# Attention in nine query blocks: queries split earlier, weights split last, scores ahead of turned blocks

## The edit

VectorE makes the high part of the queries in two halves, behind the second and the fourth maximum, where it made it whole behind the seventh. GpSimd splits the weights behind both pairs' queries, where it split them between the second pair's keys and queries. The sums are inverted before they are turned: RINV is [128 x 9] per pair, turned by a matmul, and copied out of PSUM to TURNED. On TensorE the next pair's scores come before this pair's turned blocks in each group, and the inverses, the back and the front products each stand one group later. On SyncE's queue the write of the inverses comes before the load of values, and the read back after it.

```diff
--- before.py
+++ after.py
@@ -136,8 +136,9 @@
         o = R + 143360
         IDF = at("IDF", o, [P])
         IDR = at("IDR", o + 512, [P], F32R)
-        SUMG = at("SUMG", o + 1024, [P])
-        RINV = at("RINV", o + 1536, [P])
+        SUMG = at("SUMG", o + 1024, [2, 10])
+        RINV = at("RINV", o + 1120, [2, 10])
+        TURNED = at("TURNED", o + 1536, [P])
         MU = at("MU", o + 2048, [2, CD])
         OMU = at("OMU", o + 2080, [2, CD])
         NMAX = at("NMAX", o + 2112, [10])
@@ -158,7 +159,8 @@
         key_hi, key_scaled, key_lo = sem("key_hi"), sem("key_scaled"), sem("key_lo")
         first_key_hi, first_key_lo = sem("first_key_hi"), sem("first_key_lo")
         s_ready, max_done, exp_done = sem("s_ready"), sem("max_done"), sem("exp_done")
-        sums_turned, guard_done, rinv_done = sem("sums_turned"), sem("guard_done"), sem("rinv_done")
+        guard_done, rinv_done = sem("guard_done"), sem("rinv_done")
+        rinv_turned, rinv_kept = sem("rinv_turned"), sem("rinv_kept")
         inverse_out = sem("inverse_out")
         spread_in = [sem(f"spread_in{s}") for s in range(2)]
         t_ready, pt_ready, pv_done = sem("t_ready"), sem("pt_ready"), sem("pv_done")
@@ -245,15 +247,18 @@
                 sp.dma_start(VB[:, s, 0:4, :], v[pair, 0:4 * P, :].rearrange("(j p) d -> p j d", p=P)).then_inc(v_in[s], 16)
                 sp.dma_start(VB[0:HALF, s, 4, :], v[pair, 4 * P:S, :]).then_inc(v_in[s], 16)
 
-            def inverses(it, s):
+            def inverses_out(it, s):
 
 
                 pair = it * 2 + s
-                sp.wait_ge(rinv_done, pair + 1)
+                sp.wait_ge(rinv_kept, pair + 1)
                 sp.wait_ge(x_back_done, pair - 1 + XB_FREE)
                 sp.dma_start(inverse[s].rearrange("h (j q) -> j h q", q=BLOCK),
-                             RINV[0:NB, :].rearrange("p (h q) -> p h q", h=2)).then_inc(inverse_out, 16)
-                sp.wait_ge(inverse_out, pair * 16 + 16)
+                             TURNED[0:NB, :].rearrange("p (h q) -> p h q", h=2)).then_inc(inverse_out, 16)
+
+            def inverses_in(it, s):
+
+                sp.wait_ge(inverse_out, (it * 2 + s) * 16 + 16)
                 for h in range(2):
                     sp.dma_start(SPREAD[s][DH * h:DH * h + DH, :],
                                  inverse[s, h:h + 1, :].to_broadcast([DH, S])).then_inc(spread_in[s], 16)
@@ -276,21 +281,27 @@
             next_keys_queries(1, 0)
             with sp.Fori(1, PAIRS // 2 - 1) as it:
                 next_keys_queries(it, 1)
+                inverses_out(it - 1, 0)
                 values(it - 1, 1)
-                inverses(it - 1, 0)
+                inverses_in(it - 1, 0)
                 next_keys_queries(it + 1, 0)
+                inverses_out(it - 1, 1)
                 values(it, 0)
-                inverses(it - 1, 1)
+                inverses_in(it - 1, 1)
                 weights(it)
             next_keys_queries(PAIRS // 2 - 1, 1)
+            inverses_out(PAIRS // 2 - 2, 0)
             values(PAIRS // 2 - 2, 1)
-            inverses(PAIRS // 2 - 2, 0)
+            inverses_in(PAIRS // 2 - 2, 0)
+            inverses_out(PAIRS // 2 - 2, 1)
             values(PAIRS // 2 - 1, 0)
-            inverses(PAIRS // 2 - 2, 1)
+            inverses_in(PAIRS // 2 - 2, 1)
             weights(PAIRS // 2 - 1)
+            inverses_out(PAIRS // 2 - 1, 0)
             values(PAIRS // 2 - 1, 1)
-            for s in range(2):
-                inverses(PAIRS // 2 - 1, s)
+            inverses_in(PAIRS // 2 - 1, 0)
+            inverses_out(PAIRS // 2 - 1, 1)
+            inverses_in(PAIRS // 2 - 1, 1)
 
 
             sp.wait_ge(tok_zero, 2)
@@ -369,13 +380,13 @@
                                             IDF[:, :], is_transpose=True, start=True, stop=True)
                 last.then_inc(t_ready, 1)
 
-            def turn_sums(it, s):
+            def turn_inverses(it, s):
 
 
                 pair = it * 2 + s
-                pe.wait_ge(exp_done, pair * 9 + 9 + E_FREE)
+                pe.wait_ge(rinv_done, pair + 1)
                 pe.wait_ge(x_back_done, pair - 1 + XB_FREE)
-                nc.tensor.matmul(PS[0:NB, 7, 2 * P:3 * P], SUM[:, s, 0:NB], IDF[:, :], start=True, stop=True).then_inc(sums_turned, 1)
+                nc.tensor.matmul(PS[0:NB, 7, 2 * P:3 * P], RINV[:, s, 0:NB], IDF[:, :], start=True, stop=True).then_inc(rinv_turned, 1)
 
             def weigh_front(it, s):
 
@@ -409,15 +420,15 @@
             def step(it, s, before, more):
 
                 for g in range(8):
-                    turn(it, s, g)
                     for j in FOLLOWING[g] if more else ():
                         scores(*ahead(it, s, 1), j)
-                    if g == 1:
-                        turn_sums(it, s)
-                    if g == 2 and before:
-                        pe.wait_ge(guard_done, it * 2 + s + 1)
+                    turn(it, s, g)
+                    if g == 2:
+                        turn_inverses(it, s)
+                    if g == 3 and before:
+                        pe.wait_ge(rinv_kept, it * 2 + s + 1)
                         weigh_back(*before)
-                    if g == 4:
+                    if g == 5:
                         weigh_front(it, s)
 
             pe.sem_inc(t_ready, T_FREE)
@@ -554,13 +565,14 @@
 
                 return nc.vector.tensor_reduce(dst, src.unsqueeze(len(src.shape)), AX_X, ALU.max)
 
-            def queries_hi(it, s):
+            def queries_hi(it, s, part):
 
 
                 dve.wait_ge(q_in[s], it * 16 + 16)
                 if later(it):
                     dve.wait_ge(s_ready, (it * 2 + s) * 9 - 9)
-                alone(QH[:, s, :, :, :], QR[:, s, :, :, :]).then_inc(q_hi, 1)
+                js = slice(0, 4) if part == 0 else slice(4, NB)
+                alone(QH[:, s, js, :, :], QR[:, s, js, :, :]).then_inc(q_hi, 1)
 
             def maximum(it, s, j):
                 dve.wait_ge(s_ready, count(it, s, j) + 1)
@@ -571,12 +583,19 @@
             def inverse_sums(it, s):
 
                 n = it * 2 + s + 1
-                dve.wait_ge(sums_turned, n)
+                dve.wait_ge(exp_done, n * 9 + E_FREE)
+                nc.vector.tensor_scalar(SUMG[:, s, 0:9], SUM[:, s, 0:9], 1e-9, 0.0, ALU.add, ALU.add,
+                                        accum_out=SUMG[:, s, 9:10]).then_inc(guard_done, 1)
+                dve.wait_ge(guard_done, n)
+                nc.vector.reciprocal(RINV[:, s, 0:9], SUMG[:, s, 0:9]).then_inc(rinv_done, 1)
+
+            def keep_inverses(it, s):
+
+                n = it * 2 + s + 1
+                dve.wait_ge(rinv_turned, n)
                 if later(it) or s:
                     dve.wait_ge(inverse_out, n * 16 - 16)
-                nc.vector.tensor_scalar(SUMG[0:NB, :], PS[0:NB, 7, 2 * P:3 * P], 1e-9, None, ALU.add).then_inc(guard_done, 1)
-                dve.wait_ge(guard_done, n)
-                nc.vector.reciprocal(RINV[0:NB, :], SUMG[0:NB, :]).then_inc(rinv_done, 1)
+                nc.vector.tensor_copy(TURNED[0:NB, :], PS[0:NB, 7, 2 * P:3 * P]).then_inc(rinv_kept, 1)
 
             def place_of(it):
 
@@ -626,14 +645,16 @@
                 for j in range(NB):
                     if more:
                         maximum(*nxt, j)
-                    if j == 3:
+                    if casts and j in (1, 3):
+                        queries_hi(*then, j // 2)
+                    if j == 2:
                         inverse_sums(it, s)
-                    if j == 4 and before:
+                    if j == 3 and before:
                         keep_front(*before)
-                    if j == 5 and before:
+                    if j == 4:
+                        keep_inverses(it, s)
+                    if j == 6 and before:
                         keep_back(*before)
-                    if casts and j == 6:
-                        queries_hi(*then)
                 if s:
                     weights_hi(it)
 
@@ -649,15 +670,15 @@
             dve.wait_ge(first_key_hi, 1)
             nc.vector.scalar_tensor_tensor(out=KL[:, 0, :], in0=KR[:, 0, :], scalar=DH ** -0.5, in1=KH[:, 0, :].bitcast(F32),
                                            op0=ALU.mult, op1=ALU.subtract).then_inc(first_key_lo, 1)
-            dve.wait_ge(q_hi, 1)
+            dve.wait_ge(q_hi, 2)
             nc.vector.tensor_tensor(QL[:, 0, :, :, :], QR[:, 0, :, :, :], QH[:, 0, :, :, :].bitcast(F32),
                                     ALU.subtract).then_inc(q_lo, 1)
             dve.wait_ge(const_in, 16)
-            nc.vector.tensor_copy(IDR[:, :], IDF[:, :]).then_inc(const_ready, 1)
+            alone(IDR[:, :], IDF[:, :]).then_inc(const_ready, 1)
             for j in range(NB):
                 maximum(0, 0, j)
-                if j == 2:
-                    queries_hi(0, 1)
+                if j in (1, 3):
+                    queries_hi(0, 1, j // 2)
             dve.sem_inc(x_front_done, XF_FREE)
             dve.sem_inc(x_back_done, XB_FREE)
```

(6 more changed lines are left out.)

## The program it belongs to

```python
# q, k, v: (4, 8, 576, 64), float32
scores = scale * np.matmul(q, k.transpose(0, 1, 3, 2))
scores = np.where(block_i >= block_j, scores, -1e9)      # blocks of 64
scores = scores - np.max(scores, axis=-1, keepdims=True)
attn = np.exp(scores)
attn = attn / (np.sum(attn, axis=-1, keepdims=True) + 1e-09)
attn_out = np.matmul(attn, v)
# then: r * ((relu(xk @ w_k) ** 2) @ w_v), r = sigmoid(xr @ w_r),
# then: u = x + token mix of x; out = u + relu(u @ w_ch1) @ w_ch2
```

## Where the time went without the edit

| what | before |
|---|---|
| median time, 3 runs | 900.17 us (899.0 to 900.75) |
| profiled execution, its own time | 898.89 us |
| its span | 897.1 us |
| busy over the span | PE 820.3 us, PEld 748.8, DVE 368.3, ACT 266.6, POOL 265.3 |
| mean granted TensorE clock | 0.964 of full |
| busy in 120 to 160 us (of 40) | PE 31.69, DVE 21.32, ACT 23.06, POOL 21.92; granted clock 0.91 |
| busy in 280 to 320 us (of 40) | PE 40.00, DVE 20.38, ACT 12.37, POOL 16.03; granted clock 1.00 |

### One profiled run, no edit

The page is one execution under the profiler, slowest core; times in us unless marked ns, Lnnn a source line. Parts: engine busy times, 40 slices in busy tenths (PEclk is TensorE's granted clock), DMA queues, the critical chain, the costliest instruction groups (busy, mean ns, idle before and its releaser), DMA issues.

```text
span 897.1 us, 14088 instructions
## 1 busy us (share of the span) xinstructions
PE 820.3 (91%) x4848; PEld 748.8 (83%) x4848; DVE 368.3 (41%) x641; ACT 266.6 (30%) x661; POOL 265.3 (30%) x199
## 2 busy tenths in 40 slices
PE   6696696687669999999999999999999999999998
PEld 5575575566549898988989898899999999999998
DVE  6464464464466554454545726223131212222120
ACT  5554464464343322323232142121020201011010
POOL 4544536536235433343434578000000000000000
PEclk9888898798799999999999999999999999999999
DMA  6333333432112000000000330000000000000000
GB/s 221 106 120 108 126 102 98 132 122 66 56 41 80 1 0 0 0 0 0 0 0 0 140 141 1 0 0 1 36 0 0 35 0 35 0 35 0 35 0 35
DMA packets 25811, 41.99 MB, mean 47 GB/s; under 512 B 3649, under 2 KB 14657, under 8 KB 25793
## 3 DMA queue, kind: packets, MB, share of 16 engines
q1 hardware_dynamic: 25792, 41.77, 13.9%
HBM read 36.97 MB, written 4.79 MB: 47 GB/s over the span
## 4 chain that ended last, share of the span: by engine, by line
PE 78%; POOL 8%; issue 8%; DVE 4%; ACT 1%; DMA 0%; POOLq 0%; DVEq 0%; SPq 0%; ACTq 0%
PE PS L333 66%; PE PS L351 5%; POOL QL L931 4%; PE PS L368 3%; PE PS L404 2%; PE PS L390 1%; DVE XSL L728 1%; PE PS L503 1%; POOL KL L931 1%; POOL WV_LO L931 1%; POOL KR L942 1%; POOL KH L940 1%; DVE XSH L726 1%; DVE WKR_HI L622 0%; DMA QR<-in_qT 0%
## 5 line engine op out<-in xcount | busy, mean ns | idle before, releaser
L351 PE MATMUL PS<-KH,QH 128*128 128x288 f32 (+8 forms) x160 | 64.3, 402 | 62.8 <-POOL QL L931 54.6
L567 DVE TENSOR_REDUCE NMAX<-PS 128x1 f32<-128x64 f32 (+2 forms) x144 | 69.5, 485 | 118.8 <-PE PS L351 117.6
L925 ACT ACTIVATE HH<-PS 128x384 fp32r<-128x384 f32 x72 | 35.4, 492 | 239.1 <-PE PS L333 239.1
L333 PE MATMUL PS<-UH,C_HI 128*128 128x384 f32 x288 | 96.2, 334 | 0.0
L333 PE MATMUL PS<-UL,C_HI 128*128 128x384 f32 x288 | 96.2, 334 | 0.0
L333 PE MATMUL PS<-UH,C_LO 128*128 128x384 f32 x288 | 96.2, 334 | 0.0
L333 PE MATMUL PS<-HH,C_LO 128*128 128x384 f32 x288 | 96.2, 334 | 0.0
L333 PE MATMUL PS<-HH,C_HI 128*128 128x384 f32 x288 | 96.2, 334 | 0.0
L333 PE MATMUL PS<-HL,C_HI 128*128 128x384 f32 x288 | 96.2, 334 | 0.0
L835 ACT COPY PT<-PS 128x512 f32<-128x512 f32 (+3 forms) x128 | 62.9, 493 | 107.0 <-PE PS L368 106.3
L351 PEld LDWEIGHTS PS<-KH,QH 128*128 128x128 f32 x160 | 35.6, 222 | 66.8 <-issue 60.6
(11 more groups left out here) (104 smaller groups left out, 1810.7 us busy)
## 6 DMA issues: line engine op xcount, KB each, us to landing
QR<-in_qT SPq DMA_DIRECT2D x16, 576.0 KB, 4.3
C_RAW<-in_w_c SPq DMA_DIRECT2D x2, 3072.0 KB, 10.6
KR<-in_kT SPq DMA_DIRECT2D x16, 288.0 KB, 2.8
SPREAD<-inverse SPq DMA_DIRECT2D x32, 144.0 KB, 2.9
VB<-in_v SPq DMA_DIRECT2D x16, 256.0 KB, 2.6
out<-XU SPq DMA_DIRECT2D x5, 768.0 KB, 3.3
WKR_RAW<-in_w_kr SPq DMA_DIRECT2D x8, 384.0 KB, 3.6
WV_RAW<-in_w_v SPq DMA_DIRECT2D x8, 256.0 KB, 3.8
```

The source lines that it names most:

```text
L333: last = nc.tensor.matmul(o, a, b, start=start and i == 0, stop=stop and i == n - 1)
L351: last = nc.tensor.matmul(PS[:, bank + c, 0:hi - lo], q[:, s, j, :, :].rearrange("p h q -> p (h q)"), k[:, s, lo:hi], start=n == 0, stop=n ...
L567: nc.vector.tensor_reduce(NMAX[:, j:j + 1], scores_of(s, j), AX_X if width(j) <= 512 else mybir.AxisListType.XY, ALU.max, negate=True).the ...
L925: nc.scalar.activation(HH[:, f, :], PS[:, f % 3, 0:TILE], ACT.Relu).then_inc(h_hi, 1)
```

## A guess before measuring

The prediction took TensorE to be critical in attention, starved every second pair by GpSimd's QL. 900 us less 73 saved, plus 13 given back (11 in steps, 2 at the ends), made 840 us, 8 in 10 between 826 and 860.

## Measured

Change in run time: -4.1%.

| | before | after |
|---|---|---|
| median time | 900.25 us (899.0 to 900.75) | 863.15 us (862.42 to 864.49) |
| span of the profiled execution | 897.1 us | 860.6 us |
| mean granted TensorE clock | 0.964 | 0.992 |

The ratio is 0.9592, 95% interval 0.9575 to 0.9608: 37 us faster, where 60 us were forecast. The time lies 3 us above the upper end of the range, 860 us.

The account below looks back on a forecast made before the run.

Parts of the forecast that it names:

- the wait for QL would go, with the low clock after it: TensorE in attention: the 7.3 us wait for the queries' low part and 2.6 us of low clock go each period.
- The size of the gross gain: Attention on TensorE: 7.3 + 0.5 + 2.6 = 10.4 us saved a period of two pairs, 73 us over seven.
- The turned blocks behind the scores change no amount of work.: TensorE's order in attention: putting turned blocks behind scores leaves the amount of work unchanged; no cost was listed for it.
- The allowance for what comes back: Attention steps: little ScalarE slack and VectorE's new waits give back 0.8 us in each of 14 steps, 11 us.
- The waits of 0.5 us in the other steps: TensorE's step after the long wait: its wait of 0.5 us goes too, counted once in each of seven periods.
- The way to the other side: VectorE: a late query load holds seven maxima; 5.5 us in each of 14 steps, ending near 904 us; slower 0.04.

## Review

### Why the gain came, and why it was smaller than predicted

**The outcome.** The kernel went from 900.25 to 863.15 us, because the wait of 7.3 us for the queries' low part QL, once in every two steps of attention, is gone. A step is TensorE's work from one pair's first score chunk to the next pair's. The weights' split on GpSimd stood ahead of QL and itself waited for VectorE's last casts of the step. With nothing but those two calls swapped in the kernel before, the time was 836.46 us. The rest of the change gave 27 us of that back, 18 of them by the new order of scores and turned blocks on TensorE.

**The ladder.** Each row adds a part to the one above; the step is the mean of 13 steps of TensorE. The first row's step less its wait of 0.51 us for QL is 11.18 us of work, as long as an undisturbed step of the kernel before (11.2 us).

| parts in the kernel | time | step |
|---|---|---|
| weights last alone | 836.46 us | 11.69 us |
| and the queries' high part early, in halves | 840.78 us | 11.95 us |
| and inversion before turning, later products, SyncE's order | 845.28 us | 12.26 us |
| and scores ahead of the turned blocks: the whole change | 863.15 us | 13.30 us |

**That the wait for QL would go, with the low clock after it: right.** Before, the first score matmul waited 54.6 us for GpSimd's QL over attention; after, not at all. The clock went with it. Before, the stretch right behind such a wait ran at half the full clock (1.2 GHz), while the stretch of a step without it had 1.00; windows of the kernel before:

```profile
109.09:115.00 5.91, 5.91 (x26) 4.94 (x28) 2.54 (x7) 2.07 (x9) 3.54 (x3) 0.50 0.42 150
115.00:123.00 8.00, 7.99 (x65) 6.22 (x65) 4.65 (x10) 4.91 (x15) 2.30 (x1) 0.99 0.23 74
91.00:101.80 10.80, 10.80 (x88) 8.56 (x87) 6.97 (x15) 7.79 (x25) 3.16 (x3) 1.00 0.45 144
```

After, 40 to 200 us is at 1.00 throughout. The steps behind such a wait took 13.51 and 14.41 us by turns before, 2.3 us more on average than the 11.69 us of the same step, with the same wait of 0.5 us in it, once the swap had kept the clock up. The Trainium skill (page "TensorE: Matmul & The Clock Gate", section "HAM oscillation — how this bites in real kernels") describes the same loop for a wait for a DMA: a wait in each iteration returns the array to its low clock and the next work starts slow. This trace agrees for a wait for another engine, with 0.50 behind 7.29 us of idle time.

**The size of the gross gain: nearly right, but for the short waits.** 73 us were summed as seven periods of two steps, each with 7.3 us of long wait, 0.5 us of short wait and 2.6 us of low clock. The swap alone measured 64 us and kept a wait of 0.5 us in both steps of a period, 7 us over seven; that makes 71. The other 2 us are no more than what came of taking one period of 32.87 us for all: periods of 32.87 and 31.98 us alternate, (238.81 - 44.21) / 6 is 32.43 us on average, which is 3 us less over seven.

**The failing step: "The turned blocks behind the scores change no amount of work."** The prediction put the new order on TensorE at nothing, with this reason. It is true of the work, but the order decided what ScalarE waited for. With the turned blocks first again, the changed kernel took 845.28 us: the new order costs 17.9 us, 1.04 us in each of the 13 steps and the rest at their ends. In the kernel before it costs 22 us when put in alone. The mechanism has four links. The fifth chunk of scores (320 keys) needs the PSUM bank of the first chunk, so it waits for the first exponential; on ScalarE that exponential stands behind a copy; the copy waits for the second group's turned blocks; and the change puts those behind the third and fourth chunks, right ahead of the fifth. So TensorE gives ScalarE its work late and then has nothing to do but wait for it, 0.98 us in a step. Swapping copy and exponential on ScalarE alone, with TensorE's order kept, gave 845.23 us, the same recovery. The Trainium skill (same page, section "Architectural detail: the array is 16× 32×32, not 1× 128×128") says that ScalarE takes its instructions strictly in order. The trace agrees: the first exponential started at 109.85, right behind the copy at 109.36, though its maximum was there from 107.15 on and ScalarE idled 1.22 us ahead of the copy.

**The allowance for what comes back: too small, and its reason wrong.** 0.8 us a step, 11 us, was allowed because ScalarE seemed close to its limit, busy 9.5 us of a step of 11.2. The step went from 11.2 to 13.3 us, 2.1 us: 1.04 by the new order, 0.77 with the queries' high part early, 0.31 with the inversion, the later products and SyncE's order. ScalarE's load was not the limit. The 9.5 us were read from a window that held more than its share of it; from 44.21 to 238.81 us it was busy 100.89 us in 12 steps, 8.4 us a step. It was busy 25.28 of 40 us in the changed kernel (80 to 120 us) and 28.45 of 40 in the faster kernel with the swap alone. Without the new order the allowance would have come closer: a step of 12.26 us and 845.28 us, against a forecast of 840. The kernel that has only the two queue changes, at 840.78 us, matches the forecast by luck: it lacks the rest of the change, and its step grew by 0.77 us for another reason than ScalarE's load.

**The waits of 0.5 us in the other steps were counted as a gain: wrong.** Making the queries' high part QH early removes them, but alone it made the kernel slower, 905.28 against 900.78 us in the same comparison, and on top of the swap it cost 4.3 us. The traces show why. While TensorE waited those 0.5 us, ScalarE started the last exponential of the pair before, and the third score chunk needs it: with QH early the first chunk starts sooner, and the third waits instead, 1.65 us behind the first where it was 1.10. And the second half of QH stands on VectorE right ahead of the guard of the sums, for which the back products wait, 0.27 us later than before. Together that is 0.82 us a step, for 0.51 saved. No run took the two apart. Which part of the inversion, the later products and SyncE's order costs the other 4.5 us was not separated either. With them, the back products wait for TURNED, the copy of the turned inverses, 7.0 us in all, where with the old inversion they wait 3.5 us for its guard.

**The way to the other side, a query load that lands late: did not occur.** After, no maximum and no split of the loop waited for QR; its load took 5.4 us where it took 4.3.

### What to carry to other kernels

When an engine idles once per period for an operand, look at what stands ahead of that operand's producer in its own queue, and try that swap alone first: here it was worth more than the whole bundle. Before two groups are swapped on one engine, follow each group's consumer on the next engine: if that engine takes them in a fixed order, and a buffer's reuse leads back, the swap can close a circle though no work is added. A short wait may cover another one: removing it gains only what nothing else waits for. ScalarE at 71% busy was no limit here; which instruction waits behind which is read from the timelines.

### What was not expected of the hardware

- TensorE did not need slack from ScalarE: steps of 11.69 us ran with ScalarE busy 28.45 of 40 us, and the 0.5 us above the shortest step before the change (11.2 us) are the wait for QL.
- After the last attention step the granted clock was 0.66 from 218 to 238 us in the changed kernel, behind a wait of 5.9 us; from the last step's start to the next layer it took 35.4 us, 2 us more than before. With the turned blocks first again the same stretch took 33.7 us (184.85 to 218.50), with the same wait of 5.9 us in it, so nearly all of those 2 us belongs to the new order too: its last step of scores lies in this stretch.
